# Second MLP of a three-part fp32 kernel: products of the earlier pair placed between the tiles of the next pair

### What is the reference?

```python
def reference(**kwargs):
    attn_out = _attn_ref(q, k, v, alpha)          # (4, 8, 768, 48), a decayed state
    x = attn_out.transpose(0, 2, 1, 3).reshape(4, 768, 384)
    x = _moe_ref(x, w_ch1, w_ch2)                 # FFT mixing, norm, first MLP
    return _moe2_ref(x, w_tok1, w_tok2, w2_ch1, w2_ch2)

def _moe2_ref(x, w_tok1, w_tok2, w_ch1, w_ch2):
    xt = x.transpose(0, 2, 1)
    h = np.maximum(xt @ w_tok1, 0.0) @ w_tok2
    u = x + h.transpose(0, 2, 1)
    h2 = np.maximum(u @ w_ch1, 0.0) @ w_ch2       # the second MLP: 384 -> 1536 -> 384
    return (u + h2).astype(np.float32)
```

### Which lines change?

`pair_products` becomes a generator with four stretches of two products: A11 and A12; the two of bank `IN_E`; the two of `IN_F`; A22 and S1 (behind its wait for `s_tlo`). In pairs with `p % 3` of 1 or 2, one stretch of the earlier pair's products runs behind each of the four tiles. The earlier pair's whole block stood behind the fourth tile before. The last pair of a half still runs its own 8 products at once behind that, and then `kept_products`. The very first such place (`n == 0`, `p == 1`) keeps the old order.

```diff
@@ pair_products
                 if last:
                     done[0].then_inc(s_ev, 1)
                     done[1].then_inc(s_ev, 1)
+                yield
                 for bank_, blocks in ((IN_E, (B11, B21)), (IN_F, (B12, B22))):
                     product(bank_, D0, p, block(n, p, blocks[0]), first, False)
                     mm = product(bank_, D1, p, block(n, p, blocks[1]), False, last)
                     if last:
                         mm.then_inc(s_ev, 1)
+                    yield
                 pe.wait_ge(s_tlo, 4 * pair + 4)
                 mm = product(IN_C, A22, p, block_sum(p, T4), first, last)
...
                     product(IN_B, S1, p, block_sum(p, T1), first, last).then_inc(s_set, 1)
+                yield
@@ for n in range(B): for p in range(NP): for i in range(4):
                         layer1(n, p, i)
                         if n == 0 and 4 * p + i < NC:
                             turn(B - 1, 4 * p + i)
-                    if p % 3:
-                        pair_products(n, p - 1)
+                        if p % 3 and (n or p > 1):
+                            next(behind)
+                    if n == 0 and p == 1:
+                        for _ in behind:
+                            pass
+                    behind = pair_products(n, p)
                     if p % 3 == 2:
-                        pair_products(n, p)
+                        for _ in behind:
+                            pass
                         kept_products(n, p // 3)
```

### What does the profiler show before the change?

One profiled execution on the slowest core, in us unless ns is written; L12 is line 12 of the kernel. 1 busy time (PEld: TensorE's weight loads), 2 busy tenths in 40 slices (PEclk: granted clock), 3 DMA queues, 4 the chain that ended last, 5 costly groups with the idle time before them and its releaser, 6 DMA issues.

```text
span 881.0 us, 14999 instructions
## 1 busy us (share of the span) xinstructions
PE 869.3 (99%) x5356; PEld 839.9 (95%) x5356; DVE 606.4 (69%) x1377; ACT 402.9 (46%) x997; POOL 207.2 (24%) x333
## 2 busy tenths in 40 slices
PE   9999999999999999999999999999999999999998
PEld 6888999999999999999999999999999999999998
DVE  6679887558777378776443236778776685777777
ACT  2764554324554325554224134456436364363543
POOL 3745443023332024331013103980000000000000
PEclk9999999999999999999999999999999999999999
DMA  9904220040220121300041108700030021001001
GB/s 284 356 10 116 60 63 28 1 122 28 62 62 28 42 80 34 102 15 28 1 158 57 46 28 248 263 1 1 1 130 33 0 102 61 1 1 54 1 1 54
DMA packets 22125, 60.92 MB, mean 69 GB/s; under 512 B 1745, under 2 KB 12369, under 8 KB 19601
## 3 DMA queue, kind: packets, MB, share of 16 engines
q1 hardware_dynamic: 20896, 52.07, 18.7%
q0 software_dynamic: 1152, 7.87, 2.4%
HBM read 45.78 MB, written 14.16 MB: 68 GB/s over the span
## 4 chain that ended last, share of the span: by engine, by line
PE 90%; DVE 4%; POOL 2%; ACT 1%; DMA 1%; issue 1%; DVEq 0%; SPq 0%
PE bank L1614 15%; PE bank L1616 14%; PE bank L1615 14%; PE pair L1614 10%; PE pair L1616 10%; PE pair L1615 10%; PE pair L1632 4%; PE bank L1651 3%; PE bank L1660 2%; PE pair L1641 2%; POOL u L738 1%; PE bank L1656 1%; DMA vt<-v 1%; PE pair L1628 1%; PE bank L1621 1%
## 5 line engine op out<-in xcount | busy, mean ns | idle before, releaser
L1363 DVE SCALAR_TENSOR_TENSOR hl<-bank,hh 128x384 fp32r<-128x384 f32 x96 | 53.4, 556 | 110.2 <-ACT hh L883 110.1
L883 ACT ACTIVATE hh<-bank 128x384 fp32r<-128x384 f32 x96 | 47.1, 490 | 130.5 <-PE bank L1616 130.2
L1614 PE MATMUL bank<-nh,w1h 128*128 128x384 f32 x288 | 101.8, 353 | 0.2 <-DVE nl L1320 0.2
L1614 PE MATMUL pair<-w2h,hh 128*128 128x384 f32 x288 | 101.3, 352 | 0.0
L1614 PE MATMUL bank<-u2h,w3h 128*128 128x384 f32 x288 | 97.0, 337 | 0.5 <-ACT raw_h L972 0.5
L1615 PE MATMUL pair<-w2l,hh 128*128 128x384 f32 x288 | 96.9, 336 | 0.0
L1616 PE MATMUL pair<-w2h,hl 128*128 128x384 f32 x288 | 96.9, 336 | 0.0
L1616 PE MATMUL bank<-nh,w1l 128*128 128x384 f32 x288 | 96.8, 336 | 0.0
L1615 PE MATMUL bank<-nl,w1h 128*128 128x384 f32 x288 | 96.8, 336 | 0.0
L1616 PE MATMUL bank<-u2h,w3l 128*128 128x384 f32 x288 | 96.5, 335 | 0.0
L1615 PE MATMUL bank<-u2l,w3h 128*128 128x384 f32 x288 | 96.4, 335 | 0.0
(11 more groups left out here) (269 smaller groups left out, 2331.8 us busy)
## 6 DMA issues: line engine op xcount, KB each, us to landing
qkap<-qka SPq DMA_DIRECT2D x15, 1011.5 KB, 6.4
vt<-v SPq DMA_DIRECT2D x16, 288.0 KB, 7.1
raw_a<-w_ch SPq DMA_DIRECT2D x6, 768.0 KB, 10.6
mid<-u SPq DMA_DIRECT2D x8, 576.0 KB, 2.8
out<-sumt SPq DMA_DIRECT2D x11, 384.0 KB, 2.3
xr<-mid SPq DMA_DIRECT2D x7, 576.0 KB, 5.0
raw_b<-w_ch SPq DMA_DIRECT2D x3, 768.0 KB, 5.2
wcs<-w_ch SPq DMA_DIRECT2D x6, 384.0 KB, 6.3
```

Of the source, the lines that this page charges most:

```text
L883: act.activation(hh[:, s % 4, :], bank[s % 2][:, 0:HALF], ACT.Relu).then_inc(s_hhi, 1)
L1363: dve.scalar_tensor_tensor(out=hl[:, s % 4, :], in0=bank[s % 2][:, 0:HALF], scalar=0.0, in1=hh[:, s % 4, :].bitcast(F32), op0=ALU.max, op1 ...
L1614: pe.matmul(out_ap, wh, rh, start=first, stop=False)
```

### What were the times without the change?

| what | value |
|---|---|
| median of 3 runs | 882.32 us (881.8 to 882.54) |
| the profiled execution: its own time, its span | 882.8 us, 881.0 us |
| PE busy, matmuls | 869.3 us (99%), 5356 |
| DVE busy | 606.4 us (69%) |
| ACT busy | 402.9 us (46%) |
| PE share of the chain that ended last | 90% |
| PE busy from 600 to 850 us | 249.06 of 250 us |
| all PE waits listed from 600 us on | 0.5 us (for ACT `raw_h`) and 0.4 us (for DVE `sumt`), once each |
| granted PE clock from 600 to 850 us | 1.00 |

### What was expected?

The prediction took TensorE to bound the stage, so any new wait adds to the time. It summed 882.3 + 16 + 18 + 2 = 918 us and predicted 917 us, with a range of 905 to 926 us.

### Faster or slower?

Change in run time: +5.0%.

The kernel with the change took 925.81 us (median of 4 runs, 924.9 to 928.06) against 882.43 us before (4 runs in the same comparison): 43.4 us more, a ratio of 1.0499 (95% interval 1.0486 to 1.0511). It is slower.

What follows compares the result with a forecast made beforehand.

Steps and rivals of the forecast that it cites:

- The main cause: TensorE, behind a pair's fourth tile: 18 of 24 matmuls that covered that tile's splits move ahead of its end, bringing waits.
- Second pair of a half: A22 there, needing the last low sum from ACT, waits about 2.3 us in seven places: 16 us.
- Third pair: Waits of 0.8 us before its own products, 0.3 us more, then at S4: about 2.2 us in each of 8 halves, 18 us.
- The chain S4 at the end of a half: After the third pair: S4 can start only some 9.2 us behind the fourth tile, where 39 matmuls take 6.8.
- First two products in the second pair: First stretch of a half's first pair, one tile behind it, waits for a low block: about 0.3 us, seven times, 2 us.
- 882.3 + 16 + 18 + 2: Whole kernel: the time before plus the waits of second pair, third pair and first stretch, giving 918 us.
- The way to the other side: Fourth tile's splits: ACT and DVE run far enough ahead, time about 882 us; chances 0.02 within 0.2%, 0.02 faster.
- A price for going back and forth between tiles and products: Experiments' rival: switching on TensorE costs in itself, in proportion to stretches moved; about 904 us for either pair alone; no chance given.

### Why was the prediction right in its direction and 9 us short?

The change was forecast to cost 35 us (917 us, from a sum of 918); it cost 43.4 us. The measured 925.81 us lies at the upper end of the stated range of 905 to 926 us, and the profiled execution (928.06 us, span 45.3 us longer than before) beyond it.

**The main cause was foreseen.** The products behind the fourth tile of a pair are cover: while TensorE works on them, ACT and DVE split that tile and the sums. The change moves 18 of the 24 matmuls (3.12 us) ahead of the end of that tile, and TensorE reaches its semaphores sooner than ACT and DVE can fulfil them. Together these waits make 36.2 us of the 45.3 us by which the span grew; the forecast had 36 us for them.

**Second pair of a half (three pairs make a half), 16 us forecast.** Its A22 product needs the low parts of the earlier pair's four sums. TensorE waited there 7 x 2.31 = 16.2 us. The wait comes from ACT's program order, in which the last sum's high part stands behind the fourth tile's block: with the splits of the first pair's sums placed earlier on ACT and nothing else altered, it vanished, and the kernel took 906.14 us instead of about 926.

**Third pair, 18 us forecast.** The 0.8 us ahead of its own products measured 0.85. Its own A22 was to wait 0.3 us and waited 0.17. The chain S4 at the end of a half, which needs a bank that DVE has to empty first, was to start 9.2 us behind the fourth tile, and did so after 9.3 us on average (8.7 in the first half of a batch, 9.7 to 10.1 in the second); its wait grew by 1.11 us a half. That is 17.0 us of waits. With the third pair spread alone, the kernel took 901.13 us, 18.0 us more than before; the rest there is mostly restarts.

**First two products in the second pair, 2 us forecast.** They wait for the last low block, one tile behind it. It was 0.43 us each instead of 0.3, 3.0 us in all: TensorE started 0.15 us behind the end of that block's split, where it started 0.05 us behind at the other waits. Why is open. The three terms were off by +0.2, -1.0 and +1.0 us, so that their sum came out to 0.2 us is in part luck.

**The step that failed is the sum, "882.3 + 16 + 18 + 2".** It adds waits to a stream of matmuls that it takes to go on at 0.173 us each, as if a gap cost only its own length; what comes behind a gap was put at nothing, without a reason. Two costs are missing. After each gap the second matmul starts 0.28 us behind the first (0.25 us after the gaps of 0.43 us): 37 restarts against 5 before, 3.2 us more. And after four of the seven 2.31 us gaps the granted clock fell to half, 1.6 us lost each time, 6.3 us in all in the profiled execution and, by an estimate, some 4 us in the median one. These 9.5 us, or about 7.5 us at the median, are what the sum lacked. With 12 matmuls whose results nothing uses in each of these gaps, the profiled execution kept a mean clock of 1.000 against 0.992 and its span was 6.5 us shorter, although A22 started no earlier after its tile. The median gained only 2.9 us, as other executions of the changed kernel had lost less (clock 0.994 to 0.995) and those of the filled one were not all at 1.000. So the cost of the clock is shown by an experiment; that of the restarts is only read from the distances between starts, and what makes a restart slow is open.

**The way to the other side,** that the spread products would let ACT and DVE run ahead, failed for the reason given: ACT cannot run ahead of a block that stands before the needed split in its own program. It is half true once that order is changed, since the wait ahead of A22 then closes; the third pair's splits do follow their own last tile, so its waits stay.

**A price for going back and forth between tiles and products** was the rival to all this. With the second pair spread alone the kernel took 911.06 us, with the third alone 901.13 us, for 28 and 32 stretches of two products each, and starts stay 0.17 to 0.18 us apart where a product follows a tile or a tile a product. No such price was seen.

### What carries over to other kernels?

Work that stands behind the last tile of a group is cover for what the other engines still do on that tile. Before moving it forward, write down for each semaphore what is left between the tile's end and the wait, and what the engine it waits for has in its program ahead of that signal; here this gave 36 us of waits where 36.2 us were measured. Then add the cost behind a gap: on a TensorE that was busy without a break, each gap here also brought a slow restart (0.1 us), and one of 2 us or more sometimes a stretch at half clock (1.6 us).

### What did the runs show of the hardware?

- Gaps of 2.0 to 2.3 us without a matmul, in a stage otherwise busy, can bring the granted clock down to 0.50. In three of the four places of the whole change it came down after the gap, when TensorE was busy again, and in the fourth the first matmul behind the gap was slow already. It did so after four of seven gaps of 2.31 us in the whole change, four of seven with the second pair spread alone, and one of 2.04 us with ACT's order changed; the gaps of 2.03 to 2.04 us in the whole change, with the third pair spread alone and in the filled kernel had none, and neither had any of the gaps of 0.4 to 1.7 us in these traces. So it differs from place to place and between executions (mean clock 0.992 to 0.995 in four of the same kernel). The Trainium skill's page "TensorE: Matmul & The Clock Gate", section "Part 1: The HAM clock gate", describes a gate that goes to 1.2 GHz on idleness and whose transitions fall differently from run to run; the traces agree with both.
- At half clock a matmul of 384 columns started every 0.32 us, at full clock every 0.173 us.
- The second matmul after a gap starts 0.28 us after the first, 0.1 us late, also at a granted clock of 1.00. After the gaps of 0.43 us it was 0.25 us.
